# Attention scores from stacked high and low halves, with the mask inside the matmul

**Profile.** The page is one execution under the profiler, slowest core; times in us unless marked ns, Lnnn a source line. Parts: engine busy times, 40 slices in busy tenths (PEclk is TensorE's granted clock), DMA queues, the critical chain, the costliest instruction groups (busy, mean ns, idle before and its releaser), DMA issues.

```text
span 964.4 us, 16462 instructions
## 1 busy us (share of the span) xinstructions
PE 952.8 (99%) x6306; PEld 850.6 (88%) x6306; DVE 753.9 (78%) x1284; ACT 503.7 (52%) x937; POOL 169.5 (18%) x225
## 2 busy tenths in 40 slices
PE   8999999999999999999999999999999999999998
PEld 7888888888999899998999999899998999999997
DVE  6999999999999998666667866666786766677765
ACT  7999999954454444434434433343443334344543
POOL 7799988810000000000000000000000000000000
PEclk9999999999999999999999999999999999999999
DMA  3342334047566557876656676665667666565752
GB/s 108 87 136 86 85 89 148 15 145 249 179 198 225 184 196 249 251 226 207 217 182 202 205 255 224 207 216 176 202 210 237 224 208 209 180 205 186 238 193 92
DMA packets 71582, 176.79 MB, mean 183 GB/s; under 512 B 27088, under 2 KB 28624, under 8 KB 71504
## 3 DMA queue, kind: packets, MB, share of 16 engines
q1 hardware_dynamic: 71504, 175.73, 56.5%
HBM read 154.18 MB, written 21.53 MB: 182 GB/s over the span
## 4 chain that ended last, share of the span: by engine, by line
PE 92%; ACT 3%; DVE 2%; issue 2%; DVEq 0%
PE banks L1138 41%; PE banks L1282 33%; PE banks L1098 5%; PE banks L1243 5%; PE banks L1119 4%; PE banks L1077 3%; ACT probs L611 2%; ACT x_moved L622 1%; DVE x_sum L799 1%; DVE pT_lo L790 1%; PE banks L1130 1%; PE banks L1158 0%; PE banks L1083 0%; DVE neg_max L765 0%; DVE total L933 0%
## 5 line engine op out<-in xcount | busy, mean ns | idle before, releaser
L664 ACT CAST h_hi<-h_sum 128x512 fp32r<-128x512 f32 (+2 forms) x224 | 145.9, 652 | 366.2 <-DVE h_sum L873 232.2
L1282 PE MATMUL banks<-w_hi,h_hi 128*128 128x256 f32 x896 | 253.6, 283 | 0.0
L1282 PE MATMUL banks<-w_lo,h_hi 128*128 128x256 f32 x896 | 253.5, 283 | 0.0
L1282 PE MATMUL banks<-w_hi,h_lo 128*128 128x256 f32 x896 | 253.0, 282 | 0.0
L1138 PE MATMUL banks<-x_lo,w_hi 128*128 128x512 f32 (+1 forms) x640 | 237.5, 371 | 0.1
L1138 PE MATMUL banks<-x_hi,w_lo 128*128 128x512 f32 (+1 forms) x640 | 236.9, 370 | 0.0
L1138 PE MATMUL banks<-x_hi,w_hi 128*128 128x512 f32 (+1 forms) x640 | 235.4, 368 | 0.0
L873 DVE SCALAR_TENSOR_TENSOR h_sum<-banks,gate 128x512 f32<-128x512 f32 (+1 forms) x160 | 101.9, 637 | 135.2 <-PE banks L1138 135.1
L1282 PEld LDWEIGHTS banks<-w_hi,h_lo 128*128 128x128 f32 x896 | 171.5, 191 | 5.3 <-DVE w_lo L849 0.2
L1282 PEld LDWEIGHTS banks<-w_lo,h_hi 128*128 128x128 f32 x896 | 171.5, 191 | 4.9
L1282 PEld LDWEIGHTS banks<-w_hi,h_hi 128*128 128x128 f32 x896 | 171.5, 191 | 0.0
(11 more groups left out here) (104 smaller groups left out, 1229.4 us busy)
## 6 DMA issues: line engine op xcount, KB each, us to landing
w_raw<-w SPq DMA_DIRECT2D x131, 512.0 KB, 3.7
w_hi<-sums_d SPq DMA_DIRECT2D x48, 512.0 KB, 5.7
w_lo<-sums_d SPq DMA_DIRECT2D x48, 512.0 KB, 6.5
w_late<-w SPq DMA_DIRECT2D x29, 512.0 KB, 4.3
qk_raw<-qk SPq DMA_DIRECT2D x15, 608.0 KB, 3.8
sums_d<-w_hi SPq DMA_DIRECT2D x16, 512.0 KB, 5.6
sums_d<-w_lo SPq DMA_DIRECT2D x16, 512.0 KB, 6.7
v_raw<-v SPq DMA_DIRECT2D x32, 160.0 KB, 2.9
```

The lines of the kernel that those rows point to most:

```text
L664: nc.scalar.copy(h_hi[r][:, first:end, 0:half], h_sum[r][:, first:end, 0:half]).then_inc(h_hi_done, 1)
L1282: last = nc.tensor.matmul(banks[:, P_BANK[p], words], x[r][:, a, tokens], y[r][:, w, :], start=i == 0 and t == 0 and m == 0, stop=i == STA ...
```

**Starting point.**

| what | before |
|---|---|
| time, median of 3 runs | 968.05 us (966.36 to 969.96) |
| profiled execution, its own time / span | 966.23 us / 964.4 us |
| granted TensorE clock | 1.00 |
| PE / DVE / ACT / POOL busy, whole span | 99% / 78% / 52% / 18% |
| PE / DVE / ACT / POOL busy, 100 to 120 us | 19.4 / 18.4 / 18.7 / 18.6 of 20 us |
| first score matmul of two pairs in sequence | 107.72 us, 119.43 us |
| GpSimd scales the first pair's tail (L542, L544) | 16.02 to 17.06 us |
| first expert matmul (L1138) | 189.82 us |
| DMA, mean over the span | 183 GB/s |

**Task.**

```python
scores = scale * np.matmul(q, k.transpose(0, 1, 3, 2))
mask = block_i >= block_j
scores = np.where(mask, scores, -1000000000.0)
attn = softmax(scores)
out_attn = np.matmul(attn, v)          # -> x, 2304 x 512
p = domain_probs / (domain_probs.sum(-1, keepdims=True) + 1e-09)
for e in range(E):
    h = np.maximum(x @ w1[e], 0.0)
    out += p[:, e:e + 1] * (h @ w2[e])
```

**Patch.** From pair 2 on, twelve transfers a pair copy the split q and k to two pairs of tiles. In the first, the high half of q stands over its low half, and the high half of k over itself; in the second, the high half of q stands over rows of zeros and ones, and the low half of k over rows of zeros and of -2^30. So two full-height matmuls a head give all three products and the mask. GpSimd writes the mask rows once, and eight transfers place them. q and k have three slots instead of two, and the order of GpSimd's splits, of the loads, and of the first expert weights' loads changes with that. The diff, without the placing of the tiles:

```diff
@@ -266,6 +301,12 @@
             b = slot_bank(p, c)
             return banks[:, b + h, 0:(c + 1) * P] if c < FULL else banks[:, b:b + 2, 0:HALF]
 
+        STACKS = 12
+
+        def stacks(p):
+
+            return stacked[p % 2], 16 * STACKS * ((p - STACKED) // 2 + 1)
+
         def x_cols(p):
             at = (p % PER_BATCH) * N + (p // PER_BATCH) * S
             return slice(at, at + S)
@@ -354,8 +395,32 @@
         def _(sp):
             def load_qk(p):
 
-                wait(sp, scores_ready, CHUNKS * (p - 1))
-                sp.dma_start(qk_raw[p % 2][:, :], qk[p]).then_inc(qk_loaded[p % 2], 16)
+                if p >= STACKED + QK_SLOTS:
+                    sp.wait_ge(*stacks(p - QK_SLOTS))
+                else:
+                    wait(sp, scores_ready, CHUNKS * (p - QK_SLOTS + 1))
+                sp.dma_start(qk_raw[p % QK_SLOTS][:, :], qk[p]).then_inc(qk_loaded[p % QK_SLOTS], 16)
+
+            def place_masks():
+                sp.wait_ge(masks_made, 2)
+                for r in range(2):
+                    for h in range(2):
+                        sp.dma_start(q_mask[r][D:P, h, :].bitcast(F32),
+                                     x_sum[0:D].rearrange("p a b -> p (a b)")[:, 0:QW]).then_inc(masks_placed, 16)
+                        sp.dma_start(k_mask[r][h][D:P].bitcast(F32), x_moved[0:D, :]).then_inc(masks_placed, 16)
+
+            def stack(p):
+                r, c = p % 2, p % QK_SLOTS
+                sp.wait_ge(qk_ready, 2 * p)
+
+                if p >= STACKED + 2:
+                    sp.wait_ge(scores_ready, CHUNKS * (p - 1))
+                for h in range(2):
+                    head = slice(h * D, (h + 1) * D)
+                    for dst, src in ((q_both[r][0:D, h, :], qk_hi[c][head, 0:QW]), (k_twice[r][h][0:D], qk_hi[c][head, QW:QK]),
+                                     (k_twice[r][h][D:P], qk_hi[c][head, QW:QK]), (q_both[r][D:P, h, :], qk_lo[c][head, 0:QW]),
+                                     (q_mask[r][0:D, h, :], qk_hi[c][head, 0:QW]), (k_mask[r][h][0:D], qk_lo[c][head, QW:QK])):
+                        sp.dma_start(dst.bitcast(F32), src.bitcast(F32)).then_inc(stacked[r], 16)
 
             def load_v(p):
 
@@ -443,13 +508,21 @@
             sp.dma_start(gate_raw[:, :, :], gates).then_inc(gate_spread, 16)
             load_qk(1)
             load_v(0)
+            load_qk(2)
             load_v(1)
-            load_qk(2)
-            for p in range(2, PAIRS):
+            place_masks()
+            for p in range(1, PAIRS):
                 if p + 1 < PAIRS:
-                    load_qk(p + 1)
-                load_v(p)
-                if p == PAIRS - 3:
+                    stack(p + 1)
+
+                for n in (3,) if p == 1 else (4, 5) if p == 2 else (p + 3,):
+                    if n < PAIRS:
+                        load_qk(n)
+                if p > 1:
+                    load_v(p)
+                if p == PAIRS - 1:
+
+                    sp.wait_ge(scores_ready, CHUNKS * (PAIRS - 1))
                     load_w1(0)
                     load_w1(1)
                     load_w2(0)
@@ -491,6 +564,18 @@
             nc.gpsimd.memset(prob_sum[:, :, :, 1], EPS)
             nc.gpsimd.memset(prob_sum[:, FULL, 1, 0:1], 1.0).then_inc(zeroed, 1)
 
+            def make_masks():
+
+                ones = x_sum[0:D].rearrange("p a b -> p (a b)")
+                nc.gpsimd.memset(ones[:, 0:QW], 0.0).then_inc(masks_cleared, 1)
+                nc.gpsimd.memset(x_moved[0:D, :], 0.0).then_inc(masks_cleared, 1)
+                ones = ones[:, 0:FULL * P].rearrange("p (c w) -> p c w", w=P)[:, :, 0:BLOCK]
+                masked = x_moved[0:D, 0:FULL * P].rearrange("p (c w) -> p c w", w=P)[:, :, BLOCK:P]
+                for n, (at, value) in enumerate(((ones, 1.0), (masked, MASKED))):
+                    pool.wait_ge(masks_cleared, n + 1)
+                    nc.gpsimd.affine_select(out=at, in_=at, compare_op=ALU.not_equal, fill=value, base=0,
+                                            pattern=[[-1, FULL], [0, BLOCK]], channel_multiplier=1).then_inc(masks_made, 1)
+
             def sum_gates():
                 pool.wait_ge(gate_spread, 16)
                 nc.gpsimd.tensor_tensor(gate_sum[:, :], gate_raw[:, 0, :], gate_raw[:, 1, :], ALU.add).then_inc(gate_summed, 1)
@@ -507,8 +592,8 @@
                 last.then_inc(gate_ready, 1)
 
             def split_qk(p):
-                r = p % 2
-                pool.wait_ge(qk_loaded[r], 16 * ((p + 1) // 2 if r else p // 2))
+                r = p % QK_SLOTS
+                pool.wait_ge(qk_loaded[r], 16 * (p // QK_SLOTS + (1 if r else 0)))
                 nc.gpsimd.tensor_scalar(qk_hi[r][:, QW:QK], qk_raw[r][:, QW:QK], 1.0, 1.0, ALU.mult,
                                         ALU.mult).then_inc(qk_hi_done, 1)
                 nc.gpsimd.tensor_scalar(qk_raw[r][:, 0:QW], qk_raw[r][:, 0:QW], SCALE, 1.0, ALU.mult,
@@ -574,6 +659,7 @@
                 pool.wait_ge(w2_summed, 3)
                 nc.gpsimd.tensor_tensor(raw[:, T4, :], raw[:, T2, :], raw[:, B21, :], ALU.subtract).then_inc(w2_summed, 1)
 
+            make_masks()
             sum_gates()
             for t in range(PAIRS + 1):
                 if t == 2:
@@ -587,10 +673,15 @@
                 if t == PAIRS:
                     widen_inverse(t - 1)
                     first_w2_sums()
-                if t + 1 < PAIRS:
-                    split_qk(t + 1)
+                if t == 0:
+                    split_qk(1)
+                elif t > STACKED and t + 2 < PAIRS:
+                    split_qk(t + 2)
                 if t < PAIRS:
                     split_v(t)
+                if t <= STACKED:
+
+                    split_qk(t + 2)
                 if t == PAIRS - 1:
                     split_first_w1()
 
@@ -619,6 +710,9 @@
             def move_output(n, p, h):
                 act.wait_ge(x_done[n], len(heads_of_part[n]) * (p + 1))
                 at, size, words = place_of(n, h)
+                if p == 0 and n == 0:
+
+                    act.wait_ge(masks_placed, 16 * 8)
                 nc.scalar.copy(x_moved[h * D:(h + 1) * D, at:at + size],
                                banks[(1 - h) * D:(2 - h) * D, X_BANK[n], words:words + size]).then_inc(x_moved_out[n], 1)
 
@@ -793,6 +887,9 @@
                 if n == 0:
 
                     wait(dve, x_ready, p - 1)
+                    if p == 0:
+
+                        dve.wait_ge(masks_placed, 16 * 8)
                 dve.wait_ge(x_moved_out[n], len(heads_of_part[n]) * (p + 1))
                 own = slice(h * D, (h + 1) * D)
                 at, size, words = place_of(n, h)
@@ -1060,11 +1157,31 @@
                 r = p % 2
                 if p == 0 and c in (0, CUT // P):
                     pe.wait_ge(qk_first_lo, 2 if c == 0 else 4)
+                elif c == 0 and p < STACKED:
+                    pe.wait_ge(qk_ready, 2 * p)
                 elif c == 0:
-                    pe.wait_ge(qk_ready, 2 * p)
+                    pe.wait_ge(*stacks(p))
+                    if p == STACKED:
+                        pe.wait_ge(masks_placed, 16 * 8)
 
                 wait(pe, exp_done, exps(p, c - 2) if c >= 2 else exps(p - 1, c + FULL - 1))
                 b = slot_bank(p, c)
+                if p >= STACKED:
+                    rows = slice(c * P, (c + 1) * P)
+                    halves = ((q_both[r], k_twice[r]), (q_mask[r], k_mask[r]))
+                    for h in range(2):
+                        for n, (x, y) in enumerate(halves):
+                            if c < FULL:
+                                last = nc.tensor.matmul(banks[:, b + h, 0:(c + 1) * P], x[:, h, rows], y[h][:, 0:(c + 1) * P],
+                                                        start=n == 0, stop=n == 1)
+                                continue
+
+                            for i in range(2):
+                                last = nc.tensor.matmul(banks[:, b + i, 0:HALF], x[:, h, rows],
+                                                        y[h][:, i * HALF:(i + 1) * HALF],
+                                                        start=h == 0 and n == 0, stop=h == 1 and n == 1)
+                    last.then_inc(scores_ready, 1)
+                    return
                 q_hi, q_lo = (qk_hi[r][:, 0:QW], qk_lo[r][:, 0:QW])
                 k_hi, k_lo = (qk_hi[r][:, QW:QK], qk_lo[r][:, QW:QK])
                 rows = slice(c * P, (c + 1) * P)
```

More of the change, by code:

```diff
@@ L118, in place_h @@
             return top
+        weights = top
         for r in range(2):
@@ L137, in block_attention_moe, with place_qk @@
         above = top
[L139 to L142, removed]
+        STACKED = 2
+        QK_SLOTS = 3
+        qk_hi, qk_lo, qk_raw = [None] * QK_SLOTS, [None] * QK_SLOTS, [None] * QK_SLOTS
+        q_both, q_mask, k_twice, k_mask = [None] * 2, [None] * 2, [None] * 2, [None] * 2
+        def place_qk(r, top):
             qk_hi[r], top = place(f"qk_hi{r}", [P, QK], F32R, top)
@@ L145, in block_attention_moe, with place_q @@
```

(26 more changed lines are left out.)

**After the run.** Change in run time: +4.4%.

The kernel after takes 1008.64 us (median of 4 runs, 1006.56 to 1015.58), the kernel before 967.3 us in the same comparison: a ratio of 1.0435, 95% interval 1.0377 to 1.0494, so about 41 us slower. The profiled execution is the slowest of the four, 1015.58 us beside a span of 1013.8 us; it is 49.4 us longer than the profiled span before.

The account below looks back on a forecast made before the run. Attention was taken as busiest on TensorE, 97%, with ScalarE and VectorE over 90% and GpSimd about 90%. From 967.3 us, +16 for the start, -2 for TensorE and -1 for catching up made +13: 981 us, range 967 to 998.

Parts of the forecast that it names:

- In the steady state they have some 14 us: Attention's later pairs: twelve copies need 4.5 us of issue, 6.5 us at 290 GB/s, and have 14 us; no loss.
- +16 for the start: First attention pairs: GpSimd's splits, waiting for late loads, hold up tail scaling: 3, 3, 8 and 2 us, 16 us slower.
- Then GpSimd is two pairs ahead and the loss stops: Attention after pair 4: GpSimd's splits run two pairs ahead, so later pairs lose no further time.
- -2 for TensorE, -1 for what catching up gives back: Attention: full-height matmuls save 2 us over 14 pairs, and catching up after the start gives back 1 us.
- The first weights: Expert weights' first loads: they come later but have 8 us before use, so no loss.

**Why the prediction was wrong: right direction, a third of the size.**

The forecast was 981 us, 13 us slower; measured were 1008.64 us, 41 us slower. The main cause is the twelve SBUF-to-SBUF transfers a pair: they share one queue and sixteen DMA engines with the loads of q, k and V, fill both, and let GpSimd wait for loads in program order, with TensorE behind it. Cutting them down to one small copy a pair from pair 4 on gave 18 of the 41 us back. The other 23 us are lost in the first pairs; that the copies cause most of these too is read from the waits in the trace, and no run took them away.

**"In the steady state they have some 14 us"**, said of the twelve copies, with no loss forecast there, is the step that failed. It held the copies' duration against their own deadline, and left out what stands behind them in the queue. An issue was taken at 0.34 to 0.4 us, that of a load standing alone, and took 0.60 us behind others, 7.6 us for twelve instead of 4.5, whatever the size. The bytes were taken at 290 GB/s, which loads alone had reached, 6.5 us a pair; pair 2's copies alone moved 229 GB/s with the engines 96% busy, some 8.2 us a pair by estimate (1.87 MB at that rate), and the mix of copies and loads 231 GB/s at 97% with V's load issued first. V's load, issued after all that, took 7.91 us to land and stopped GpSimd; GpSimd's wait for V came to 49 us. The later pairs lost 18 us that the forecast didn't have: with one small transfer a pair instead of twelve full ones, from pair 4 on, the kernel took 990.2 us instead of 1008.6 us, and with twelve small ones 996.6 us: 12 us by the bytes and 6 us by the issues. Issuing V's load ahead of the copies, all bytes kept, gave back as much as cutting the bytes did, to 996.4 us, and from pair 7 on only 1.6 us were lost instead of 11.3 us: the later loss is mostly V's place in the full queue. Loads on a queue of their own, apart from the copies, were not tried.

The Trainium skill, "DMA: Bandwidth & Descriptors", section "Bandwidth", gives 435 GB/s as the ceiling of copies within SBUF and says that small descriptors don't slow them as they do loads from HBM. By that figure a pair's 1.87 MB of copies would take an estimated 4.3 us. The trace doesn't agree: copies alone, in rows of 2.3 to 2.6 KB, came to 229 GB/s at 96% busy, 8.2 us. The measurement decides. Every copy here reads and writes 64 of the 128 partitions; whether that sets the rate, no run shows.

**"+16 for the start"** was the right mechanism, sized too small. The chain foreseen was there: the tail scaling behind the split of pair 2 (3 us forecast, 3.5 us of TensorE's wait measured), pair 3's load behind the transfers (3 us, 5.0 us measured), V's load behind transfers and two loads (8 us, 10.6 us measured in two waits), then a last round (2 us, 5.1 us): 24 us instead of 16. The same slow issues and the lower rate are in each: pair 3's load was there at 34.4 us, not 30, and V's, for pair 2, only at 56.5 us. In the kernel with one small transfer a pair from pair 4 on, the start stands alone: 990.2 us, 23 us slower than before. No run took the start's loss away. Loading the first pairs' q, k and V ahead of the copies let pair 4 begin 12 us earlier, but then the DMA engines were nearly always busy for 43 us, at 216 GB/s, and pair 6 waited 7.4 us for its tiles; the time, 993.4 us, was that of V ahead in all pairs alone.

**"Then GpSimd is two pairs ahead and the loss stops"** was wrong in the kernel after, 31 us behind at pair 5 and 49.5 us at pair 15. It is right only where the transfers are all but left out: there every later pair takes 11.72 to 11.77 us.

**"-2 for TensorE, -1 for what catching up gives back"** came to nothing. Undisturbed pairs took 11.7 us before and after. The 512-column chunk was to fall from 1.01 us to 0.96 us; its four full-height matmuls took 1.01 us, since the second starts 0.32 us after the first and only the later ones 0.23 us apart. The last chunk lost 0.28 us, not 0.2 us. TensorE's busy time fell by 0.15 us a pair, and no pair became shorter by it. The reason that so little was to be had is visible before: two half-height matmuls of 512 columns, in the two halves of the array, took 0.31 to 0.33 us together, not twice the 0.23 us of a full one. The Trainium skill, "TensorE: Matmul & The Clock Gate", part "Packing small matmuls — row/col tiling", says that matmuls in different row groups run at once; this trace agrees in part, since two overlapped but took 1.4 times one.

**The first weights** loaded late without harm, as forecast: 774.5 us passed from the first expert matmul to the end, against 774.7 us.

The granted clock fell after each stall, to 1.2 GHz, the lower of its two levels (0.50 of full speed from 22 to 28 us), and matmuls of 512 columns started 0.43 us apart for some us instead of 0.23. With matmuls put into the waits the clock was 0.995 instead of 0.973, and the time the same, 1012.4 us against 1008.6 us with overlapping intervals. So no cost of the low clock by itself is shown. The added matmuls took time of their own, 3.7 us in a pair that had no wait left, so a cost of a few us stays open.

**What to carry to other kernels.**

Price an added transfer three times: for its bytes against what the DMA engines move in the same stretch, for its issues on the queue, and for every load that is issued behind it. A copy can meet its own deadline with ease and still hold up the load after it, and an engine that works in program order passes one late load on to everything behind it. Before half-height matmuls are replaced, read in the timeline how far the two halves already run at once.

**What the runs showed of the hardware that wasn't expected.**

In a run of transfers an issue took the sync queue 0.60 us, for a copy of 64 columns as for one of 640, and 0.58 us or more for a 608 KB load that stood behind them; the same load standing alone took it 0.34 us, and the first copy of a run 0.47 us. Copies within SBUF over 64 partitions, alone in flight, kept the DMA engines 96% busy at 229 GB/s, and mixed with loads 97% busy at 231 GB/s, while slices with loads alone had reached 290 GB/s and more in the kernel before.
